# Third pair's loads behind the operands of head 1, idle products from the first microsecond, and head 0's products for the maxima made twice

**Profile.** How to read it: one execution, slowest core, us unless ns; L and a number is a source line. 1 busy time by engine, 2 the same in 40 slices (tenths; PEclk the granted TensorE clock), 3 DMA queues, 4 the chain that set the end, 5 groups by cost and what they waited for, 6 DMA issues and landing times. The chain is left out here.

```text
span 828.9 us, 14221 instructions
## 1 busy us (share of the span) xinstructions
PE 782.2 (94%) x4736; PEld 714.8 (86%) x4736; DVE 380.9 (46%) x875; ACT 377.0 (45%) x655; POOL 399.6 (48%) x326
## 2 busy tenths in 40 slices
PE   6899999999999999999999999982699999999986
PEld 5789889889888889999999999972699999899986
DVE  7466666666563552422232243225455345445400
ACT  3567767777677555545545554520012211211221
POOL 5467777777675986556556675630100011101001
PEclk8899999999999999999999999985599999999998
DMA  7467666674553000100000010010645364454631
GB/s 155 115 157 164 144 160 156 143 179 99 145 117 103 1 0 0 39 0 0 10 29 0 0 40 0 0 39 2 221 150 183 133 205 158 154 207 139 210 134 38
DMA packets 43687, 81.38 MB, mean 98 GB/s; under 512 B 17176, under 2 KB 17176, under 8 KB 43136
## 3 DMA queue, kind: packets, MB, share of 16 engines
q1 hardware_dynamic: 41440, 74.58, 32.0%
q0 software_dynamic: 2048, 6.29, 2.3%
q10 hardware_dynamic: 160, 0.00, 0.0%
HBM read 54.55 MB, written 6.29 MB: 73 GB/s over the span
## 5 line engine op out<-in xcount | busy, mean ns | idle before, releaser
L918 PE MATMUL banks<-xt_hi,split_parts 128*128 128x384 f32 (+1 forms) x512 | 141.3, 337 | 0.5 <-POOL split_parts L942 0.5
L310 POOL TENSOR_TENSOR pt_lo<-pt,pt_hi 128x768 fp32r<-128x768 f32 x64 | 117.7, 1845 | 48.6 <-ACT pt_hi L441 41.2
L942 POOL TENSOR_TENSOR split_parts<-w_in_sb,split_parts 128x512 fp32r<-128x512 f32 x64 | 84.9, 1327 | 85.5 <-ACT split_parts L935 84.2
L1105 DVE TENSOR_TENSOR h<-relu 128x384 f32<-128x384 f32 x64 | 42.9, 670 | 177.2 <-ACT relu L924 177.2
L1187 PE MATMUL banks<-split_parts,h_hi 128*128 128x512 f32 x384 | 120.6, 395 | 0.2
L434 ACT ACTIVATE pt<-banks 128x768 f32<-128x768 f32 x96 | 78.0, 813 | 64.9 <-PE banks L696 55.4
L552 DVE TENSOR_REDUCE mx<-banks 128x1 f32<-128x768 f32 x96 | 90.4, 957 | 27.1 <-PE banks L723 23.1
L1621 PE MATMUL banks<-x_cols,w_in_sb 128*128 128x192 f32 x512 | 97.3, 343 | 1.2 <-ACT x_cols L1401 1.1
L918 PEld LDWEIGHTS banks<-xt_hi,split_parts 128*128 128x128 f32 x512 | 93.5, 188 | 3.5 <-issue 0.9
L1635 PE MATMUL banks<-expert_hidden,w_out_sb 128*128 128x192 f32 x512 | 94.0, 334 | 0.0
L946 POOL TENSOR_TENSOR split_parts<-w_out_sb,split_parts 128x512 fp32r<-128x512 f32 x64 | 84.4, 1319 | 13.7 <-ACT split_parts L938 13.7
(11 more groups left out here) (197 smaller groups left out, 1357.7 us busy)
## 6 DMA issues: line engine op xcount, KB each, us to landing
w_in_sb<-in_moe_w SPq DMA_DIRECT2D x8, 2048.0 KB, 9.7
w_out_sb<-in_moe_w SPq DMA_DIRECT2D x8, 2048.0 KB, 8.6
w_in_sb<-in_moe_w_in SPq DMA_DIRECT2D x8, 512.0 KB, 6.8
w_out_sb<-in_moe_w_out SPq DMA_DIRECT2D x8, 512.0 KB, 5.6
w_out_sb<-in_k SPq DMA_DIRECT2D x16, 192.0 KB, 3.7
w_out_sb<-in_q SPq DMA_DIRECT2D x16, 192.0 KB, 4.1
v_raw<-in_v SPq DMA_DIRECT2D x16, 192.0 KB, 3.4
ka<-split_parts SPq DMA_DIRECT2D x16, 192.0 KB, 3.0
```

The lines of the kernel that those rows point to most:

```text
L310: pool.tensor_tensor(pt_lo[x % 2][:], pt[j % 2][:], pt_hi[x % 2][:].bitcast(fp32), ALU.subtract).then_inc(los, 1)
L918: last = pe.matmul(PB[i][:, 0:HALF], w_[:, k, :], x_[:, xs], start=n == 0, stop=n == 3 * DT - 1)
L942: pool.tensor_tensor(wil[i], in_view(f), wih[i].bitcast(fp32), ALU.subtract).then_inc(wils, 1)
L1105: dve.tensor_tensor(h32[i][:], r32[i][:], r32[i][:], ALU.mult)
```

**Old kernel.**

- device time, median of 3 runs: 827.67 us (827.25 to 829.22)
- the profiled execution: its time: 830.64 us
- the profiled execution: its span: 828.9 us
- TensorE busy with products: 782.2 us (94%)
- VectorE, ScalarE, GpSimd busy: 380.9, 377.0, 399.6 us
- granted TensorE clock, mean: 0.962

**Task.**

```python
def _attn_ref(q, k, v, proj):                    # q, k, v: (2, 8, 768, 64), proj: (64, 6)
    q_bits = (np.einsum('bhsd,dk->bhsk', q, proj) > 0).astype(np.int64)
    k_bits = (np.einsum('bhsd,dk->bhsk', k, proj) > 0).astype(np.int64)
    powers = 2 ** np.arange(6)
    mask = np.sum(q_bits * powers, -1)[:, :, :, None] == np.sum(k_bits * powers, -1)[:, :, None, :]
    scores = 1.0 / np.sqrt(64) * np.matmul(q, k.transpose(0, 1, 3, 2))
    scores = np.where(mask, scores, -1000000000.0)
    scores = scores - np.max(scores, axis=-1, keepdims=True)
    attn = np.exp(scores)
    attn = attn / (np.sum(attn, axis=-1, keepdims=True) + 1e-09)
    return np.matmul(attn, v)

def _moe_ref(x, w_in, w_out):                    # x: (1536, 512), w_in: (512, 2048)
    h = np.maximum(x @ w_in, 0.0)
    return h * h @ w_out

def _moe2_ref(x, w_gate, w1, w2):                # 8 experts, F = 1024
    cap = N // E
    logits = x @ w_gate
    for idx in np.argsort(-logits.flatten()):    # best logits first, cap tokens an expert
        ...
    for e in range(E):
        mask = assigned == e
        out[mask] = np.maximum(x[mask] @ w1[e], 0.0) @ w2[e]
    return out
```

**Change tried.** The loads of the third pair's k and q (`more_k(2)`, `more_q(2)`) move on the SyncE queue from ahead of head 1's operands to behind them; their splits (`k_high(2)` on ScalarE, `k_low(2)` on GpSimd) move back to the middle of the first pair. TensorE's idle products read a tile that VectorE zeroes first, start on that alone, and are 14 in number where they were 9. In head 0 the products for the maxima of tiles 2 to 5 are issued twice into the same place.

```diff
--- before.py
+++ after.py
@@ names: one semaphore more, zero_tile @@
...
@@ -242,8 +242,6 @@
             load_k(1)
             load_q(1)
             sp.wait_ge(cleared, 1)
-            more_k(2)
-            more_q(2)
             for p in range(PAIRS):
                 asm_kb(2 * p + 1, 1)
                 part_ka(1, p % 2)
@@ -254,6 +252,9 @@
                     load_v(2 * p + 1, 1)
                 weights(2 * p)
                 part_qa(1, p % 2)
+                if not p:
+                    more_k(2)
+                    more_q(2)
                 weights(2 * p + 1)
                 if p + 1 < PAIRS:
                     asm_kb(2 * p + 2, 0)
@@ -347,13 +348,15 @@
             k_low(pool, 1)
             q_low(pool, 1)
             for p in range(PAIRS):
-                if p + 2 < PAIRS:
+                if p and p + 2 < PAIRS:
                     k_low(pool, p + 2)
                 low_part(2 * p, 1)
                 low_part(2 * p, 2)
                 low_part(2 * p, 3)
                 low_part(2 * p, 4)
                 v_low_part(2 * p + 1, 1)
+                if not p:
+                    k_low(pool, 2)
                 if p + 2 < PAIRS:
                     q_low(pool, p + 2)
                 if p + 2 == PAIRS:
@@ -470,7 +473,8 @@
             for p in range(PAIRS):
                 expo(2 * p, 0)
                 sums(2 * p - 1, 1)
-                k_high(p + 2)
+                if p:
+                    k_high(p + 2)
                 expo(2 * p, 1)
                 expo_high(2 * p, 1)
                 expo(2 * p, 2)
@@ -483,6 +487,8 @@
                 expo(2 * p, 5)
                 high(p - 1)
                 row(2 * p + 1, 1)
+                if not p:
+                    k_high(2)
                 q_high(p + 2)
                 if p + 2 == PAIRS:
 
@@ -518,14 +524,14 @@
 
         @block.vector
         def _(dve):
+            dve.memset(vs[1][:].bitcast(fp32), 0.0).then_inc(zero_tile, 1)
             for t in (p_hi, p_lo):
                 dve.memset(t[:].bitcast(fp32), 0.0)
             dve.memset(kb[0][LOW, :].bitcast(fp32), 0.0)
             dve.memset(qb[0][LOW, :].bitcast(fp32), 0.0)
             dve.drain()
             dve.memset(kb[0][0:1, :].bitcast(fp32), -1.0)
-            for t in vs:
-                dve.memset(t[:].bitcast(fp32), 0.0)
+            dve.memset(vs[0][:].bitcast(fp32), 0.0)
             dve.drain().then_inc(zeroed, 1)
             dve.wait_ge(proj_in, 32)
             for i in range(2):
@@ -655,8 +661,6 @@
 
         @block.tensor
         def _(pe):
-            pe.wait_ge(made, 2)
-
             def project(slot, hi, lo, low, count, done):
                 for h in range(2):
                     c = slice(h * HALF, (h + 1) * HALF)
@@ -696,7 +700,7 @@
                     last = pe.matmul(ST[:, h, 0:HALF], kb[i][:, kc], qb[i][:, c], start=False, stop=True)
                 last.then_inc(st, 1)
 
-            def scores(m, i, p, j, prepared):
+            def scores(m, i, p, j, prepared, times=1):
 
                 if j == 0:
 
@@ -719,8 +723,8 @@
                     pe.wait_ge(mxs, 6 * m + j - 1)
                 qcol = slice(j * P, (j + 1) * P)
                 slot = (PREP, SM)[j % 2]
-                for h in range(2):
-                    last = pe.matmul(slot[:, h, 0:HALF], qb[i][:, qcol], kb[i][:, h * HALF:(h + 1) * HALF],
+                for h in range(2 * times):
+                    last = pe.matmul(slot[:, h % 2, 0:HALF], qb[i][:, qcol], kb[i][:, h % 2 * HALF:(h % 2 + 1) * HALF],
                                      start=True, stop=True)
                 last.then_inc(sm, 1)
 
@@ -850,15 +854,18 @@
             def keep_warm(slot, n):
 
                 for _ in range(n):
-                    pe.matmul(slot[:, 0, 0:HALF], identr[:], identr[:].unsqueeze(1).broadcast_to([P, 3, P]), start=True, stop=True)
-
-            keep_warm(PREP, 9)
+                    pe.matmul(slot[:, 0, 0:HALF], vs[1][:], vs[1][:].unsqueeze(1).broadcast_to([P, 3, P]), start=True, stop=True)
+
+            pe.wait_ge(zero_tile, 1)
+            keep_warm(PREP, 14)
+            pe.wait_ge(made, 2)
             pe.wait_ge(proj_split, 1)
 
             z_k(0, 0, ST)
             z_q(0, 0, O)
             for j in range(6):
-                scores(0, 0, 0, j, None)
+
+                scores(0, 0, 0, j, None, 2 if j > 1 else 1)
             pe.wait_ge(mxs, 5)
             keep_warm(PREP, 3)
             rows(0, 0)
```

More of the change, by code:

```diff
@@ L120, in attention @@
         PREP, ST, SM, O = banks
-        names = ("zeroed", "made", "cleared", "proj_in", "proj_split", "k_in", "q_in", "kh_", "qh_", "kl_", "ql_",
+        names = ("zero_tile", "zeroed", "made", "cleared", "proj_in", "proj_split", "k_in", "q_in", "kh_", "qh_", "kl_", "ql_",
                  "zk", "zq", "kbits", "qbits", "first_bits", "ka_in0", "ka_in1", "kb_in0", "kb_in1", "qa_in0", "qa_in1", "qb_in0", "qb_in1", "row_free", "v_in0", "v_in1", "vhs", "vls", "vsum",
                  "sm", "mxs", "mns", "mr", "mrow", "mrc", "vs_", "st", "ex", "his", "fell", "pvh", "pvl", "pvf", "num_", "t1", "rec", "nrm", "xh")
-        (zeroed, made, cleared, proj_in, proj_split, k_in, q_in, kh_, qh_, kl_, ql_,
+        (zero_tile, zeroed, made, cleared, proj_in, proj_split, k_in, q_in, kh_, qh_, kl_, ql_,
          zk, zq, kbits, qbits, first_bits, ka_in0, ka_in1, kb_in0, kb_in1, qa_in0, qa_in1, qb_in0, qb_in1, row_free, v_in0, v_in1, vhs, vls, vsum,
```

**Predicted.** TensorE was taken to bound the attention stage, so a wait removed in the first pair reaches the end. 3.2 + 1.6 + 0.5 - 0.2 = 5.1 us, from 827.7 to 822.6 us, range 819.5 to 825.8.

**Outcome.** New time over old: 0.995, so faster.

The changed kernel took 824.86 us (median of 17 runs, 822.07 to 828.55); the kernel before, run beside it, 829.25 us (median of 17 runs, 826.52 to 830.75). The ratio is 0.995, 95% interval 0.9939 to 0.9961: faster by 0.5%, some 4.1 us. The prediction was 822.6 us, which against the 827.67 us known then is a ratio of 0.9939.

The account below looks back on a forecast made before the run.

Parts of the forecast that it names:

- The wait: Before head 1's first products: TensorE's 3.23 us idle goes, as kb and qb's bits are issued earlier; 3.2 us gained.
- The clock after the wait: After head 1's first products start: 0.50 and 0.71 of the clock, mostly avoided by continuous work; 1.6 us gained.
- The clock during the maxima: Head 0's maxima, clock 0.52 from 15 us: doubled products may hold it up; capped near 1 us, counted 0.5 us.
- The idle products: Ahead of the maxima: earlier idle products alone gain nothing, since VectorE's splits and bits set the start of the maxima.
- The moved splits: Head 1's first microseconds: third pair's splits share them, where ScalarE and GpSimd seem to have room; 0.2 us taken off.
- the way to slower: Moved splits hold up head 1's exponentials and low parts, TensorE waits, clock falls: 830 us; chance of slower 0.03.

**Why the prediction was right.**

The forecast was 822.6 us from 827.7, 0.6% faster. Measured were 824.86 us beside 829.25 us of the kernel before, ratio 0.995 (0.9939 to 0.9961), and in a second measurement 0.9928 (0.9909 to 0.9947). The forecast was for the right reason in the main. The cause is the order of the SyncE queue, together with the place of the splits that depend on it: with the third pair's loads and splits moved alone, the kernel took 824.31 us beside 829.27 us, ratio 0.9946 (0.9932 to 0.9961), the whole gain. In the traces it is read at a mark, the start of head 0's last product with the unsplit v tile: 39.82 us before, 34.91 us in the changed kernel, and 35.23 us with the loads and splits alone, which is 4.6 of the 4.9 us. The other two edits without the loads gave 828.21 us beside 829.27 us, ratio 0.9993 (0.9976 to 1.001), nothing that can be told from zero.

- The wait. The prediction said that TensorE's 3.23 us of idle time before head 1's first products would go, since kb would be issued at 18.8 us and qb's bits at 22.2 us and land near 25. They were issued at 18.84 and 22.16 us, the products started at 25.67 us instead of 29.28, and 1.12 us of wait was left: the operands came at about 25.7 us and not near 25, and TensorE itself came 1.5 us earlier than before. So the operands still set the start, which moved by 3.6 us; predicted were 3.2 and, for TensorE's earlier arrival, 0.5. With the loads and splits alone it moved by 3.3 us.
- The clock after the wait. The prediction took 1.6 us from the two windows with 0.50 and 0.71 of the clock. The first window was counted as 2 us of lost half clock, but TensorE works in only 1.72 us of it; by the same windows the loss is 0.9 + 0.6 = 1.4 us. In the traced pair it was 1.3 us: from head 1's first products to the mark TensorE needed 10.54 us before and 9.24 us after. The kernel before, with its wait filled by 18 idle products, needed 9.30 us, which shows that this part is the clock's. The time fell by more than the mark in that version, to 824.77 us beside 829.77 us, ratio 0.9949 (0.9932 to 0.9967), as much as in the changed kernel although its mark is 3.75 us behind; why is open, and it means that the time alone does not tell the two apart. The term was sized a little high for the traced execution, and is probably low for the mean one: traces of four other versions that kept the wait lost 1.5 us twice, 2.5 us and 2.8 us.
- The clock during the maxima. The prediction gave the doubled products 0.5 us, said that they would delay VectorE's reductions by 0.3 us, and that late operands would cap the gain. It took the operands' time as given, but kb is issued behind bits that VectorE makes after the reductions: 8.04 us after the first of these products in the changed kernel, and 7.46 and 7.48 us in two versions with single products at full clock. So the doubling itself makes the operands 0.6 us later than in those two. Taking the doubled products out of the changed kernel left the mark 0.56 us later, of which 0.28 us come from a later start of the maxima. Put into the kernel before alone, they made TensorE arrive earlier, wait 4.11 us instead of 3.23 and run at half clock for longer, so that the mark was 0.66 us later. The term should have been 0.3 us or less. That the sum came out so near is in part luck: the start of head 1's products moved by nearly the 3.7 us that the first and this term make together, but through the operands' arrival and not through TensorE's, and the clock's term, 0.3 us too high, was offset by the 0.2 us for the splits that were not lost.
- The idle products. Nothing was predicted of them, and with them alone the kernel took 829.43 us beside 829.27.
- The moved splits. The prediction took off 0.2 us and named a stop on ScalarE and GpSimd as the way to slower. From head 1's first products to the mark the changed kernel needs no longer than the kernel before with its wait filled (9.24 and 9.30 us), and from the mark to the last product of attention both traces need the same time (233.7 and 233.4 us), so no stop came. The danger lay in moving only one half of it: with the queue's order changed and the splits left in place, ScalarE sat idle for 7.65 us on the later load ahead of an exponential, and the kernel was slower than before, 831.80 us, ratio 1.0025 (1.0007 to 1.0044).

The sum at the mark was 4.9 us (39.82 to 34.91 us), predicted 5.1. That TensorE bounds the attention stage, as the prediction read from the page, carried it: from 42 to 265 us it is busy for 222.0 of 223 us in the trace of before and for 222.1 in that of after, all fourteen traces need 233.4 to 233.9 us from the mark to the last product of attention, and at the first routing product the changed kernel was 5.5 us ahead (562.7 and 557.2 us). The ratio 0.995 stands for 4.1 us (3.2 to 5.1), the second measurement for 6.0 us (4.4 to 7.6); 4.9 us lies in both intervals. Over the versions that were run, the gain in time is from 1.2 us less to 3.1 us more than the gain at the mark, so the agreement of the two to within 1 us is in part chance.

The Trainium skill's page "TensorE: Matmul & The Clock Gate", in Part 1, says that the clock gate's look at activity runs freely against the kernel and that the same kernel therefore shows different numbers of slow products from run to run. The traces here agree so far as they go; no one build was traced with both outcomes, but versions were whose TensorE work is the same up to the end of the maxima. Of six with single products and the old idle products the clock fell during the maxima in four (granted clock 0.50 to 0.72 from 15 to 17 us) and stayed at 1.00 in two; the changed kernel kept 1.00 in both its traces, and the same kernel with qb of head 1 issued ahead of ka fell to 0.50 from 13 to 15 us.

**What to carry to other kernels.**

Look at what stands ahead of an awaited transfer in its queue: a prefetch whose data TensorE first reads at 57.35 us, 38 us after its issue began, held up the operands by 3.3 us here, in part because the queue waited ahead of it for GpSimd. Moving it behind cost nothing, as long as everything that waits for it, on ScalarE and GpSimd, moved too; with the queue's order changed alone the kernel was slower than with nothing moved. Price a wait of a bound TensorE at its length and the half clock behind it (1.2 to 2.8 us after waits of 3 to 5 us), and do not speed up what runs ahead of a wait that a transfer ends, since the earlier arrival only makes the wait longer (4.11 instead of 3.23 us with the doubled products alone). Where the transfer can't come earlier, products that nothing reads in the wait win back the clock's part: 1.2 us here, with 18 of them in the wait of the kernel before.

**What the runs showed of the hardware that was not expected.**

Doubling the products for head 0's maxima makes it likelier by the count here that the clock stays up, but does not decide it. It stayed at 1.00 through head 0's maxima in five of the six traces with doubled products, and fell to 0.50 from about 12 to 15.6 us in the sixth; with single products it fell in six of eight. Later in the kernel, when it falls is not fixed by the program either. After the first layer TensorE waits 1.67 us for ScalarE, and the 16 router products that follow ran at half clock in the changed kernel (3.42 us; granted clock 0.50 from 550 to 554 us) and at full clock in the changed kernel without doubled products (2.01 us; 1.00 up to 554 us), with the same program there:

```profile
546.88 1.09 PE L1205 MATMUL banks<-ident,y_rows_sb 128*128 128x128 f32 x8 [1.67 <-ACT y_rows_sb L1075]
...
549.98 3.42 PE L1213 MATMUL banks<-w_gate_sb,y_t 128*128 128x8 f32 x16
...
557.20 0.90 PE L1569 MATMUL banks<-chosen,reaches 128*128 128x8 f16 x12 [3.80 <-DVE reaches L1488]
```

```profile
547.55 1.09 PE L1205 MATMUL banks<-ident,y_rows_sb 128*128 128x128 f32 x8 [1.67 <-ACT y_rows_sb L1075]
...
550.43 2.01 PE L1213 MATMUL banks<-w_gate_sb,y_t 128*128 128x8 f32 x16
...
556.23 0.89 PE L1569 MATMUL banks<-chosen,reaches 128*128 128x8 f16 x12 [3.79 <-DVE reaches L1488]
```

From the mark (the start of head 0's last product with the unsplit v tile) to the first routing product the fourteen traces need 520.8 to 523.4 us, and from the first expert product to the end of the last one 226.4 to 231.1 us, without an order that follows the edits. That is of the size of the up to 8 us by which runs of one kernel differ, and it is why a gain of 1 us at the head can be shown by a mark in the trace and not by the time. How far the later stages' share is chance, and how far it follows the build, is open: the kernel with its wait filled was 1.2 us ahead at the mark and some 4.2 us in time (ratio 0.9949).
